# A spectral mixer on one core: who issues the stores of the transform's items

### Which function is being tuned?

```python
def _attn_ref(x, filt_r, filt_i):
    X = np.fft.rfft(x, axis=1)
    Y = X * (filt_r + 1j * filt_i)[None, :, :]
    return np.fft.irfft(Y, n=x.shape[1], axis=1)

def _moe_ref(x, U, V, w_ch1, w_ch2):
    h = x.transpose(0, 2, 1) @ U @ V
    u = x + h.transpose(0, 2, 1)
    return u + np.maximum(u @ w_ch1, 0.0) @ w_ch2

def _moe2_ref(x, g_ln, w_ch1, w_ch2):
    xn = (x - mean(x)) / np.sqrt(var(x) + 1e-06) * g_ln
    return x + np.maximum(xn @ w_ch1, 0.0) @ w_ch2
```

### What does the change do?

In the steps, the stores of the three kinds of items are taken out of SyncE's program and put into ScalarE's, each directly behind the copy that fills its tile, with a wait of ScalarE for its own copy. Before, SyncE issued each one place later in the plan. The data, their layout in memory and the semaphores counted stay as they are. The first batch is untouched.

```diff
--- before.py
+++ after.py
@@ -489,21 +489,6 @@
                     sp.wait_ge(out_stored[s], 16 * slot_uses(OUT, n, s))
 
             def transform(g):
-                if g - 2 in COLUMNS:
-                    b, i = COLUMNS[g - 2]
-                    n = use(0, b, i)
-                    sp.wait_ge(columns_copied, item(b, i) + 1)
-                    sp.dma_start(a_columns[b][i], b_out[n % OUT][:]).then_inc(out_stored[n % OUT], 16)
-                if g - 6 in FREQUENCIES:
-                    b, i = FREQUENCIES[g - 6]
-                    n = use(1, b, i)
-                    sp.wait_ge(c_copied, item(b, i) + 1)
-                    sp.dma_start(c_units[b][i], b_out[n % OUT][:].rearrange("p (u d) -> p u d", u=2)).then_inc(out_stored[n % OUT], 16)
-                if g - 2 in ROWS:
-                    b, i = ROWS[g - 2]
-                    n = use(2, b, i)
-                    sp.wait_ge(rows_copied, item(b, i) + 1)
-                    sp.dma_start(token_rows[b][i], b_out[n % OUT][:]).then_inc(out_stored[n % OUT], 16)
                 if g + 4 in COLUMNS:
                     b, i = COLUMNS[g + 4]
                     n = use(0, b, i)
@@ -657,18 +642,24 @@
                     wait(act, out_stored[n % OUT], 16 * (n // OUT))
                     act.wait_ge(columns_summed, item(b, i) + 1)
                     act.activation(b_out[n % OUT][:], s_bank[:P, :], ACT.Copy).then_inc(columns_copied, 1)
+                    act.wait_ge(columns_copied, item(b, i) + 1)
+                    act.dma_start(a_columns[b][i], b_out[n % OUT][:]).then_inc(out_stored[n % OUT], 16)
                 if g - 5 in FREQUENCIES:
                     b, i = FREQUENCIES[g - 5]
                     n = use(1, b, i)
                     act.wait_ge(out_stored[n % OUT], 16 * (n // OUT))
                     act.wait_ge(c_summed, item(b, i) + 1)
                     act.activation(b_out[n % OUT][:], t_bank[:P, :], ACT.Copy).then_inc(c_copied, 1)
+                    act.wait_ge(c_copied, item(b, i) + 1)
+                    act.dma_start(c_units[b][i], b_out[n % OUT][:].rearrange("p (u d) -> p u d", u=2)).then_inc(out_stored[n % OUT], 16)
                 if g - 1 in ROWS:
                     b, i = ROWS[g - 1]
                     n = use(2, b, i)
                     act.wait_ge(out_stored[n % OUT], 16 * (n // OUT))
                     act.wait_ge(rows_summed, item(b, i) + 1)
                     act.activation(b_out[n % OUT][:], s_bank[:P, :], ACT.Copy).then_inc(rows_copied, 1)
+                    act.wait_ge(rows_copied, item(b, i) + 1)
+                    act.dma_start(token_rows[b][i], b_out[n % OUT][:]).then_inc(out_stored[n % OUT], 16)
 
             def transform(g):
                 if g - 3 in DONE:
```

### What does the profiler show before the change?

One profiled execution on the slowest core, in us unless ns is written; L12 is line 12 of the kernel. 1 busy time (PEld: TensorE's weight loads), 2 busy tenths in 40 slices (PEclk: granted clock), 3 DMA queues, 4 the chain that ended last, 5 costly groups with the idle time before them and its releaser, 6 DMA issues.

```text
span 1435.8 us, 21779 instructions
## 1 busy us (share of the span) xinstructions
PE 1363.8 (95%) x8444; PEld 1197.1 (83%) x8444; DVE 818.5 (57%) x1487; ACT 517.4 (36%) x935; POOL 345.0 (24%) x278
## 2 busy tenths in 40 slices
PE   6558889999999999999999999999999999999998
PEld 2435678998888898998888898898888989898888
DVE  2645568775345478775344478775345545555443
ACT  2124434543434434533434434433432222323222
POOL 2311425552222144541222144541210000000000
PEclk9767989999999999999999999999999999999999
DMA  9975654745443654745443654745431133322200
GB/s 271 225 219 185 170 136 136 180 123 137 114 143 118 152 143 129 178 112 130 128 130 114 154 144 124 174 123 130 126 113 46 44 88 81 81 50 47 60 15 23
DMA packets 287876, 179.35 MB, mean 125 GB/s; under 512 B 190769, under 2 KB 253365, under 8 KB 287629
## 3 DMA queue, kind: packets, MB, share of 16 engines
q1 hardware_dynamic: 282620, 171.53, 44.5%
q10 hardware_dynamic: 5152, 6.42, 1.3%
HBM read 104.23 MB, written 73.66 MB: 124 GB/s over the span
## 4 chain that ended last, share of the span: by engine, by line
PE 88%; DMA 5%; DVE 4%; issue 1%; ACT 1%; SPq 1%; POOL 0%; ACTq 0%; DVEq 0%
PE all_bank L104 16%; PE all_bank L105 15%; PE all_bank L106 15%; PE all_bank L1184 12%; PE all_bank L1186 12%; PE all_bank L1185 12%; DMA pre_in<-a_scr 2%; DMA a_scr<-pre_out 1%; PE all_bank L1200 1%; PE all_bank L1097 1%; PE all_bank L1096 1%; DMA pre_in<-c_scr 1%; DMA all_chunks<-in_moe_w_ch 1%; PE all_bank L1062 1%; DVE all_chunks L954 1%
## 5 line engine op out<-in xcount | busy, mean ns | idle before, releaser
L1184 PE MATMUL all_bank<-all_w_parts,all_hidden_hi 128*128 128x256 f32 x1568 | 441.6, 282 | 0.0
L1186 PE MATMUL all_bank<-all_w_parts,all_hidden_hi 128*128 128x256 f32 x1568 | 440.5, 281 | 0.0
L1185 PE MATMUL all_bank<-all_w_parts,all_hidden_lo 128*128 128x256 f32 x1568 | 440.5, 281 | 0.0
L947 DVE SCALAR_TENSOR_TENSOR all_hidden_lo<-all_bank,all_hidden_hi 128x512 fp32r<-128x512 f32 (+1 forms) x400 | 270.0, 680 | 292.0 <-ACT all_hidden_hi L724 291.3
L724 ACT ACTIVATE all_hidden_hi<-all_bank 128x512 fp32r<-128x512 f32 (+1 forms) x400 | 235.8, 589 | 455.7 <-PE all_bank L106 455.5
L104 PE MATMUL all_bank<-all_turned_lo,all_w_parts 128*128 128x512 f32 (+1 forms) x800 | 315.8, 395 | 6.0 <-DVE all_turned_lo L941 5.8
L105 PE MATMUL all_bank<-all_turned_hi,all_w_parts 128*128 128x512 f32 (+1 forms) x800 | 314.6, 393 | 0.0
L106 PE MATMUL all_bank<-all_turned_hi,all_w_parts 128*128 128x512 f32 (+1 forms) x800 | 314.3, 393 | 0.0
L1184 PEld LDWEIGHTS all_bank<-all_w_parts,all_hidden_hi 128*128 128x128 f32 x1568 | 295.5, 188 | 3.1 <-issue 1.0
L1185 PEld LDWEIGHTS all_bank<-all_w_parts,all_hidden_lo 128*128 128x128 f32 x1568 | 295.7, 189 | 1.9
L1186 PEld LDWEIGHTS all_bank<-all_w_parts,all_hidden_hi 128*128 128x128 f32 x1568 | 295.5, 188 | 0.0
(11 more groups left out here) (111 smaller groups left out, 1373.0 us busy)
## 6 DMA issues: line engine op xcount, KB each, us to landing
all_chunks<-tokens_scr SPq DMA_DIRECT2D x24, 512.0 KB, 4.3
out_y<-all_chunks SPq DMA_DIRECT2D x24, 512.0 KB, 3.0
x_scr<-all_xn SPq DMA_DIRECT2D x23, 512.0 KB, 2.9
all_blocks<-x_scr SPq DMA_DIRECT2D x184, 64.0 KB, 2.6
u_scr<-all_chunks SPq DMA_DIRECT2D x19, 512.0 KB, 4.1
all_blocks<-u_scr SPq DMA_DIRECT2D x152, 64.0 KB, 2.5
all_in<-in_x SPq DMA_DIRECT2D x42, 224.0 KB, 3.2
a_scr<-all_out SPq DMA_DIRECT2D x42, 224.0 KB, 2.3
```

Of the source, the lines that this page charges most:

```text
L947: dve.scalar_tensor_tensor(hidden_lo[:, m, 0:w], ring[e % 4][:, 0:w], 0.0, hidden_hi[:, m, 0:w].bitcast(F32), ALU.max, ALU.subtract).then_ ...
L1184: pe.matmul(to, hidden_hi[:, m, token], lo, start=m == 0, stop=False)
L1185: pe.matmul(to, hidden_lo[:, m, token], hi, start=False, stop=False)
L1186: done = pe.matmul(to, hidden_hi[:, m, token], hi, start=False, stop=m == M - 1)
```

### How fast was the old version?

| what | value |
|---|---|
| time, median of 3 runs | 1433.89 us (1432.65 to 1437.38) |
| profiled execution, its own time | 1437.64 us |
| its span | 1435.8 us |
| TensorE busy | 1363.8 us (95%) |
| VectorE busy | 818.5 us (57%) |
| ScalarE busy | 517.4 us (36%) |
| GpSimd busy | 345.0 us (24%) |
| chain that ended last | TensorE 88%, DMA 5%, VectorE 4% |
| ScalarE before L724 (high part of an MLP's sums), waiting for TensorE | 455.5 us, 389 times |
| DMA queue q1 (SyncE's) / q10 (ScalarE's) | 171.53 MB / 6.42 MB |
| longest DMA share of the chain: the load of a late matrix | 8.70 us, issued at 172.97 us |

### What was predicted before the run?

The prediction took TensorE, 95% busy, to bound the kernel. Minus 0.5 to 1 us at the first step's end and plus 0 to 1 us elsewhere gave about minus 0.5 us: 1433.4 us, range 1430.5 to 1437.

### Faster or slower?

New time over old: 0.9974, so close to no change.

Over 18 runs each, the changed kernel took 1432.68 us in the median (1428.20 to 1435.70) and the kernel before 1436.39 us (1432.65 to 1441.80). The ratio is 0.9974, with a 95% interval from 0.9962 to 0.9986: faster by 3.7 us, with bounds of 2.0 and 5.5 us. That is near the limit of what runs of this kernel can tell apart.

What follows compares the result with a forecast made beforehand.

Steps and rivals of the forecast that it cites:

- The forecast of no large change: Whole kernel: chance 0.86 for a time within 0.3% of before, 0.07 for faster, 0.07 for slower.
- Its sum: Whole kernel: minus 0.5 to 1 us at the first step's end, plus 0 to 1 us elsewhere, about minus 0.5 us.
- The load can go out 0.5 to 1 us earlier: End of first step: without two stores and an item's load ahead, SyncE issues the second late matrix's load 0.5 to 1 us earlier.
- Not more: Same load: its gain is capped at 1 us, as VectorE frees its place only at about 171.6 us.
- Everything up to the second step moves with it: End of first step: all work up to the second step shifts by the load's 0.5 to 1 us.
- The issue on ScalarE costs 0.35 to 0.4 us each, 0 to 1 us for TensorE: 126 items: some 45 us in all on ScalarE, busy for 36% of the span; adds TensorE 0 to 1 us.
- The way to the other side: Places with up to six copies: ScalarE's later copies delay TensorE, 0.1 us at each of 84 items, giving 1442 us; slower: 0.07.
- the four banks in the ring: Between TensorE and ScalarE's copies: with fills of about 1.4 us, a copy may come some 2 us late before TensorE waits.

### Why was the prediction right, and what it missed?

**The time.** The forecast was 1433.4 us, within 0.3% of before, in a range of 1430.5 to 1437 us. Measured were 1432.68 us against 1436.39 us, 0.26% less. The forecast of no large change held. Its sum, a gain of about 0.5 us, was too small: the interval of the gain begins at 2.0 us. That 1433.4 us lies only 0.7 us from the measured time is luck: the 0.5 us were taken off 1433.89 us, a median of 3 runs, and over 18 runs the kernel before takes 2.5 us more.

**The main cause of the measured outcome.** The part of the gain that the traces show lies at the end of the first step, where the whole kernel waits for the load of the second late matrix (1 MB) while the last column items of batch 1 are copied and stored. Counted from the start of the steps (ScalarE's first rounding behind the first batch), VectorE had that matrix at 44.75 us in place of 46.83 us, and ScalarE's third copy of the MLP's sums in the second step, called the third fill here, came 2.04 us sooner. With only the 14 stores of these items moved to ScalarE, it came 2.67 us sooner and the kernel took 1434.06 us against 1436.25 us (0.9973 to 1.0006); with the other 112 moved and these 14 left, it came 0.43 us later and the kernel took 1437.52 us against 1436.25 us. The 2.04 us are at the lower bound of the measured gain. What the remaining 1.7 us of the median are, or whether they are there at all, no run shows. Nor do the times single out the late matrix: with all stores and its load as well on ScalarE the third fill came only 0.34 us sooner than before, and the kernel still took 1432.93 us against 1435.73 us, with an interval (0.9977 to 1.0006) that reaches from most of the gain to none. That the late matrix is the cause rests on the traces.

**"The load can go out 0.5 to 1 us earlier."** Right. The wait from the end of VectorE's last read of the load's place to the issue of the load fell from 1.41 to 0.69 us, and from the start of the steps the load went out 0.56 us sooner. Two stores of about 0.5 us with their gaps were no longer ahead in SyncE's program; the eight block loads ahead of them took 4.42 us in place of 4.15 us.

**"Not more", with everything else moving along.** This is the step that failed. It took the load's 8.70 us as fixed, and they became 7.17 us: 1.5 us that the sum did not hold. The DMA engines moved nearly the same 2 MB in both windows, at 237 GB/s and a busy share of 0.75 before, at 283 GB/s and 0.96 after. Where the load itself was moved to ScalarE's queue as well, the load took 9.53 us, with 279 GB/s in the first 7.0 us and 44 GB/s behind them; where it alone was moved there, 10.75 us. So the landing goes with the placement of the load and the stores on the queues, and having two queues at work is not enough by itself. Each of these landings is from one trace, but they agree in groups: 8.70 and 8.94 us with the first step's stores and the load on SyncE, and 7.17 and 6.41 us with these stores on ScalarE. Why they differ was not found.

**"Everything up to the second step moves with it."** Half right. Of the 2.08 us by which VectorE had the matrix sooner, 1.22 us were left at the first fill of the second step, as VectorE's first subtraction took 1.37 us in place of 0.43 us. Another 0.82 us came behind it, as TensorE was back from 1.2 to 2.4 GHz one fill sooner. The prediction had neither term, and that they nearly cancel is chance.

The Trainium skill bears on this in "DMA: Bandwidth & Descriptors", section "Issuing engines are not separate DMA queues": DMAs of all issuing engines run on the same 16 DMA engines, and issuing from several saves only the issue time. By that rule the gain would have been that of the issue, 0.6 to 0.7 us (an estimate from it and the two traces). This case's traces do not agree for this stretch: with the stores on the other queue the landing went from 8.70 to 7.17 us, and with the load there it went to 9.53 and 10.75 us.

**"The issue on ScalarE costs 0.35 to 0.4 us each, 0 to 1 us for TensorE."** Right on both counts. A copy's end to the end of the issue is 0.34 us (0.31 us of it the issue). ScalarE's other instructions waited some 19 us in all behind it. TensorE's waits for the copies from 200 to 1150 us are 1.5 us before and after. With each store issued in two halves, ScalarE spent about 96 us on issues in place of 39 us, and neither these waits nor the time from the third fill to the end (1242.1 against 1242.2 us) grew.

**The way to the other side**, ScalarE's copies coming late at the dense places and costing 8 us, did not occur: copies late by the 0.3 us of one issue, or by the 0.7 us of two, did not add to TensorE's waits. That the four banks in the ring, at a TensorE fill of 1.4 us, take this up fits, but no run with fewer banks shows it.

**What a single pair of profiles would have told.** The profiled spans are 1435.8 and 1430.9 us. Of these 4.9 us, 4.5 arise in the first batch, whose program is untouched. The 2.0 us of the first step are followed by a loss of 1.6 us, of which about 1.4 us is the last step: there TensorE, with the same wait of 2.8 us, had a mean granted clock of 0.81 over 12 us around the wait and then 0.73 over 4 us (0.91 and 0.83 before), that is, it was longer at the lower of its two levels, 1.2 GHz, before it was back at 2.4 GHz. This loss is no price of the moved stores: it is absent where 112 of them were moved (1240.6 us behind the third fill, 1240.5 before) and nearly so where all 126 and the load were (1240.8 us), and it is there in full only in the changed kernel and in that with the halved stores.

### What carries over to other kernels?

Before a DMA issue is moved off a queue, look for the one transfer that stands on the chain near it, and ask two things of it: when it goes out, and how long it then takes. A landing time read from a trace belongs to the placement of its neighbours on the queues, and it changed here by more than the issue did (1.5 us against 0.6 us). A mean rate over the landing does not tell whether all DMA engines were slower or a few were late: look at the share in short slices. Moving the awaited load ahead is no substitute, as a store behind it can be what the next engine waits for: with that alone the load was read 4.2 us sooner and the next step's first fill came 0.2 us later. On an engine with room, an issue of 0.31 us behind each copy added nothing to TensorE's waits, here not even at more than twice the time.

### What did the runs show of the hardware?

- A load of 1 MB took 6.4 to 7.2 us when SyncE issued it without an item's store directly ahead in its queue, 8.7 and 8.9 us with one there, and 9.5 and 10.8 us from ScalarE's queue, with 1.6 to 2.3 MB moved in all meanwhile. The DMA engines' mean rate in these windows was 247 to 295, 228 to 237, and 216 to 217 GB/s. In the window with 9.5 us it was 279 GB/s for the first 7.0 us and 44 GB/s for the last 2.6 us.
- A store of an item took 6.51 us to land when it was issued behind the 1 MB load in the same queue, and a half store 6.49 us when it was issued beside it in the other one; the shortest such store took 2.2 us.
- The issue of one and the same 1 MB load occupied SyncE for 0.43 us, and ScalarE for 0.53 us in one kernel and 2.06 us in another. In the second SyncE issued a store and an item's load at the same time.
- VectorE's subtraction of 128x256 elements took 1.37 us beside one of GpSimd, and 0.43 us without.
- Half a store is no cheaper to issue than a whole one: 0.31 us at least and 0.36 to 0.39 us in the median for 56 partitions, 0.31 us for 112.
- The same program of the first batch ended up to 5.9 us apart in eight profiles (130.35 to 136.29 us), more than the change is worth.
